# First softmax tiles, key sums and input rests moved between engines in a fused attention and two-layer kernel

**Trace summary.** How to read it: one execution, slowest core, us unless ns; L and a number is a source line. 1 busy time by engine, 2 the same in 40 slices (tenths; PEclk the granted TensorE clock), 3 DMA queues, 4 the chain that set the end, 5 groups by cost and what they waited for, 6 DMA issues and landing times.

```text
span 1710.2 us, 22756 instructions
## 1 busy us (share of the span) xinstructions
PE 1675.4 (98%) x8376; PEld 1426.6 (83%) x8376; DVE 995.4 (58%) x1572; ACT 565.3 (33%) x1039; POOL 332.2 (19%) x413
## 2 busy tenths in 40 slices
PE   7999999999999999999999998999999999999999
PEld 5888888888888888888888897898888888888888
DVE  7665454364454544544355778657657657666664
ACT  3432222222222222222244444334334333333332
POOL 4513012021020020200134655102102202202000
PEclk9999999999999999999999999999999999999999
DMA  7333112021121111210214534533534544543541
GB/s 194 99 81 85 23 52 54 7 76 30 44 57 37 28 47 41 60 35 10 92 44 154 204 136 138 177 117 112 190 116 113 185 112 117 185 117 111 154 117 63
DMA packets 166766, 163.00 MB, mean 95 GB/s; under 512 B 86080, under 2 KB 102464, under 8 KB 166656
## 3 DMA queue, kind: packets, MB, share of 16 engines
q1 hardware_dynamic: 161136, 143.46, 29.5%
q0 software_dynamic: 5520, 18.09, 2.9%
HBM read 127.93 MB, written 33.55 MB: 94 GB/s over the span
## 4 chain that ended last, share of the span: by engine, by line
PE 89%; DVE 5%; issue 3%; ACT 1%; DMA 1%; SPq 0%; POOL 0%; ACTq 0%
PE y_banks L697 8%; PE h_ps L678 8%; PE h_ps L683 8%; PE h_ps L679 8%; PE y_banks L699 8%; PE y_banks L698 8%; PE h_ps L733 6%; PE h_ps L734 6%; PE h_ps L736 6%; PE y_banks L761 5%; PE y_banks L759 5%; PE y_banks L763 4%; DVE r L972 2%; PE a_banks L763 2%; PE a_banks L761 2%
## 5 line engine op out<-in xcount | busy, mean ns | idle before, releaser
L905 DVE TENSOR_TENSOR act_buf<-h_ps,act_buf 128x512 f32<-128x512 f32 x144 | 99.6, 692 | 357.4 <-ACT act_buf L1106 357.4
L733 PE MATMUL h_ps<-c_hi,w_ring 128*128 128x384 f32 x672 | 227.9, 339 | 20.1 <-DVE h L966 8.2
L1106 ACT ACTIVATE act_buf<-h_ps 128x512 f32<-128x512 f32 x144 | 86.4, 600 | 464.7 <-PE h_ps L683 464.5
L697 PE MATMUL y_banks<-g_hi,wo_hi 128*128 128x512 f32 x576 | 229.3, 398 | 0.0
L678 PE MATMUL h_ps<-x_hi,wi_hi 128*128 128x512 f32 x576 | 229.0, 398 | 0.0
L734 PE MATMUL h_ps<-c_hi,w_ring 128*128 128x384 f32 x672 | 226.6, 337 | 0.0
L679 PE MATMUL h_ps<-x_hi,wi_lo 128*128 128x512 f32 x576 | 225.3, 391 | 0.0
L699 PE MATMUL y_banks<-g_hi,wo_lo 128*128 128x512 f32 x576 | 224.8, 390 | 0.0
L698 PE MATMUL y_banks<-g_lo,wo_hi 128*128 128x512 f32 x576 | 224.6, 390 | 0.0
L972 DVE SCALAR_TENSOR_TENSOR r<-r 128x384 f32<-128x384 f32 x192 | 133.8, 697 | 121.5 <-ACT r L1171 121.3
L736 PE MATMUL h_ps<-c_lo,w_ring 128*128 128x384 f32 x672 | 171.8, 336 | 0.0
(11 more groups left out here) (152 smaller groups left out, 2722.3 us busy)
## 6 DMA issues: line engine op xcount, KB each, us to landing
w_ring<-w_sums SPq DMA_DIRECT2D x280, 256.0 KB, 2.6
w_sums<-w_ring SPq DMA_DIRECT2D x56, 256.0 KB, 2.0
x_raw<-x_scratch SPq DMA_DIRECT2D x6, 1536.0 KB, 8.2
ring<-in_moe_w_out SPq DMA_DIRECT2D x32, 256.0 KB
x_scratch<-y_buf POOLq DMA_DIRECT2D x32, 256.0 KB, 2.7
ring<-in_v SPq DMA_DIRECT2D x56, 144.0 KB
ring<-in_q SPq DMA_DIRECT2D x496, 16.0 KB
ring<-in_k SPq DMA_DIRECT2D x52, 144.0 KB
```

The costliest lines, as they stand in the source:

```text
L697: e.matmul(y_ps[m], wo_hi[:, f, part], hi, start=first, stop=False)
L733: e.matmul(bank, w[:, 0, c, :], c_hi[:, r, c, :], start=opens and c == 0, stop=False, skip_group_check=True)
```

**Starting point.**

| what | value |
|---|---|
| time, median of 3 runs | 1713.51 us (1712.58 to 1713.58) |
| the profiled execution: its time, its span | 1711.95 us, 1710.2 us |
| TensorE matmul busy | 1675.4 us, 98% |
| VectorE, ScalarE, GpSimd busy | 995.4 us (58%), 565.3 us (33%), 332.2 us (19%) |
| chain that ended last, by engine | PE 89%, DVE 5%, issue 3%, ACT 1%, DMA 1% |
| first layer's first matmul starts at | 38.79 us |
| 20 to 40 us: ScalarE busy, VectorE busy | 11.06 us, 16.47 us |
| 40 to 50 us: TensorE busy, granted clock | 7.54 us of 10, 0.83 |
| VectorE's first sum of batch 1's k | starts at 41.67 us, after 3.60 us idle, released by the transfer of k |
| four matmuls of line 683 at full clock, from 47.94 us | 0.92 us |
| VectorE's scalar_tensor_tensor, line 972, 192 of them | median 559 ns, 544 to 2199 |
| 1175 to 1304 us (one superblock of the second layer): TensorE busy | 126.56 us of 129 |

**Task.**

```python
# q, k, v: (8, 8, 576, 64); pool = 8, Sp = 72; w_in (512, 2048), w_out (2048, 512), twice
k_p = k.reshape(B, H, Sp, pool, D).mean(axis=3)
v_p = v.reshape(B, H, Sp, pool, D).mean(axis=3)
scores = (1 / sqrt(D)) * matmul(q, k_p.transpose(0, 1, 3, 2))
attn = exp(scores - max(scores)); attn = attn / (sum(attn) + 1e-09)
x = matmul(attn, v_p).transpose(0, 2, 1, 3).reshape(4608, 512)
h = x @ w1_in;  x2 = (h - tanh(h)) @ w1_out
h = x2 @ w2_in; g = where(h >= 1, h, where(h <= -1, 0, (h + 1) ** 2 / 4))
out = g @ w2_out
```

**Change tried.** For the first four tiles, VectorE forms the maxima, scales and negates them, and ScalarE forms the exponentials straight from PSUM, one head at a time (eight instructions of 128x72), with the maximum as bias and the row sum as a second output; before, VectorE subtracted the maxima, ScalarE did one exponential of 128x576, and VectorE summed the rows. For those tiles ScalarE copies both halves of the transposed P; before, VectorE copied one. Heads 4 to 7 of batch 0's k are summed by TensorE, as eight accumulating matmuls against the identity each, behind the transposes of the first tile of q; VectorE sums heads 0 to 3. The first sum of batch 1's k goes behind tile 3's rest of x in every list. In superblocks 1 to 5 of the second layer the rests 3 to 6 of x's sums go from GpSimd to VectorE, one at the end of the last group and three within the first group of the superblock; GpSimd keeps the differences (form_t).

```diff
...
@@ -250,9 +250,11 @@
...
 
         then("warm", 26)
-        for h in range(H):
+        for h in range(HH):
             then("pool_k", 0, h)
         then("transpose_q", 0)
+        for h in range(HH, H):
+            then("pool_k", 0, h)
         then("pool_v", 0, 0)
         then("warm", 8)
...
@@ -297,9 +299,9 @@
...
         then("split_w_out", 0, 1)
         then("split_w_in", 0, 5)
-        then("pool_k", 1, 0)
         then("attend", 3)
         then("split_w_out", 0, 2)
+        then("pool_k", 1, 0)
         for h in range(2):
             then("pool_v", 1, h)
...
@@ -320,6 +322,8 @@
...
 
+        K_BY_TENSOR = {(0, h) for h in range(HH, H)}
         V_BY_VECTOR = {(0, 1), (0, 2)}
         tenant = [None] * (RING + KC)
...
@@ -423,6 +432,12 @@
...
 
+        def rest_done(sblk, r):
+            if sblk:
+                return s_c_lo["vector"], 3 + R7 * (sblk - 1) + r + 1
+            return (s_c_lo["vector"], r + 1) if r < 3 else (s_c_lo["gpsimd"], r - 2)
         def raw_part(r):
...
@@ -529,8 +544,8 @@
...
                 t0 = 2 * HN * sblk
                 if sblk:
-                    e.wait_ge(s_c_lo["vector"], 3 * sblk)
-                    e.wait_ge(s_c_lo["gpsimd"], 4 * sblk)
+                    e.wait_ge(s_c_lo["vector"], 3)
+                    e.wait_ge(*rest_done(sblk - 1, R7 - 1))
                 else:
                     e.wait_ge(s_x_lo, TILES)
...
@@ -591,14 +606,24 @@
...
             def transpose_k(b):
                 bank = a_ps[0][:, 1, :]
-                e.wait_ge(s_kp, (b + 1) * H)
+                e.wait_ge(*k_pooled(b, H - 1 if b else HH - 1))
                 if b > 0:
                     e.wait_ge(s_pT[1], k_after(b))
                     if b > 1 and k_after(b) % 2 == 0:
                         e.wait_ge(s_x_lo, k_after(b))
-                for m in range(PAIRS):
+                for m in range(PAIRS if b else PAIRS // 2):
                     i = e.transpose(bank[:, m * SP:(m + 1) * SP], k_pool[b][:, m * P:(m + 1) * P], ident[0:SP, 0:SP])
                 i.then_inc(s_kT_ps, 1)
+            def pool_k(b, h):
+                if (b, h) not in K_BY_TENSOR:
+                    return
+                raw, (m, par) = k_raw(b, h), divmod(h, 2)
+                sums = a_ps[0][par * D:(par + 1) * D, 1, m * SP:(m + 1) * SP]
+                e.wait_ge(*k_landed(b, h))
+                for j in range(POOL):
+                    i = e.matmul(sums, raw[0:SP, j * D:(j + 1) * D], ident[0:SP, 0:SP], start=j == 0, stop=j == POOL - 1)
+                i.then_inc(s_kq, 1)
 
             def transpose_q(t):
...
@@ -709,10 +734,8 @@
...
                 else:
                     e.wait_ge(w_in_slot[i % WSLOTS], 16 * loads_until(i))
-                if j == 0 and r < 3:
-                    e.wait_ge(s_c_lo["vector"], 3 * sblk + r + 1)
-                elif j == 0:
-                    e.wait_ge(s_c_lo["gpsimd"], 4 * sblk + r - 2)
+                if j == 0:
+                    e.wait_ge(*rest_done(sblk, r))
                 if r == 0:
                     e.wait_ge(*((s_h12, g) if g else (s_g, STEPS - 1)))
...
@@ -806,6 +829,8 @@
...
         def vector_program(e):
             def pool_k(b, h):
+                if (b, h) in K_BY_TENSOR:
+                    return
                 buf = k_raw(b, h)
                 e.wait_ge(*k_landed(b, h))
...
@@ -840,9 +865,12 @@
...
                 e.wait_ge(s_sc, t + 1)
                 if t >= 2:
-                    e.wait_ge(s_sub, t - 1)
+                    e.wait_ge(s_exp, t - 1)
                 e.reduce_max(maxima, both, AX.X).then_inc(s_max, 1)
                 e.wait_ge(s_max, t + 1)
+                if t < TPB:
+                    e.tensor_scalar(maxima, maxima, -1.0 / (POOL * D ** 0.5), None, ALU.mult).then_inc(s_sub, 1)
+                    return
                 if before(t):
                     e.wait_ge(s_pT_ps, 2 * before(t))
...
@@ -850,23 +878,23 @@
...
             def normalise(t):
                 rows, e3 = row_sum[:, t % 2, :], prob[set_of(t)]
+                n = 3 * t - min(t, TPB)
                 e.wait_ge(s_exp, t + 1)
-                e.reduce_sum(rows, e3, AX.X).then_inc(s_sum, 1)
-                e.wait_ge(s_sum, 3 * t + 1)
+                if t >= TPB:
+                    e.reduce_sum(rows, e3, AX.X).then_inc(s_sum, 1)
+                    n += 1
+                    e.wait_ge(s_sum, n)
                 e.tensor_scalar(rows, rows, 1e-9, float(POOL), ALU.add, ALU.mult).then_inc(s_sum, 1)
-                e.wait_ge(s_sum, 3 * t + 2)
+                e.wait_ge(s_sum, n + 1)
                 e.reciprocal(rows, rows).then_inc(s_sum, 1)
-                e.wait_ge(s_sum, 3 * t + 3)
+                e.wait_ge(s_sum, n + 2)
                 e.tensor_tensor(e3, e3, rows.unsqueeze(2).to_broadcast([P, H, SP]), ALU.mult).then_inc(s_prob, 1)
 
             def transpose_p(t):
+                if t < TPB:
+                    return
                 banks = a_ps[set_of(t)]
                 e.wait_ge(s_pT_ps, 2 * t + 2)
-                if t < TPB:
-                    if before(t):
-                        e.wait_ge(s_pv, before(t))
-                    e.tensor_copy(pT[set_of(t)][0:SP, 1, :], banks[0:SP, 1, :]).then_inc(s_pT[1], 1)
-                    return
                 if t % 2 == 0:
                     e.wait_ge(s_pv, t)
...
@@ -936,7 +964,7 @@
...
 
             def x_sum(sblk, r):
-                if r > 2:
+                if r > 2 and sblk == 0:
                     return
                 e.wait_ge(s_c_hi, R7 * sblk + r + 1)
...
@@ -1000,14 +1028,19 @@
...
                 if ends:
                     x_sum(sblk + 1, 0)
+                if j == 0 and sblk:
+                    x_sum(sblk, 4)
                 activate(g, 0)
                 form_u3(g)
...
                 if ends:
                     x_sum(sblk + 1, 1)
+                if j == 0 and sblk:
+                    x_sum(sblk, 5)
                 form_h21(g)
                 activate(g, 1)
                 if j == 0 and sblk:
+                    x_sum(sblk, 6)
                     store_y2(sblk - 1, 0)
                 form_h22(g)
...
@@ -1017,6 +1050,8 @@
...
                 rest_of_g(g, 2)
                 activate(g, 3)
+                if ends:
+                    x_sum(sblk + 1, 3)
                 if g in (2, 3):
                     split_w_out(1, FC - 4 + g)
...
@@ -1047,6 +1082,18 @@
...
                 flat = prob[set_of(t)].rearrange("p h s -> p (h s)")
                 e.wait_ge(s_sub, t + 1)
+                if t < TPB:
+                    if before(t):
+                        e.wait_ge(s_pT_ps, 2 * before(t))
+                    if t >= 2:
+                        e.wait_ge(s_prob, t - 1)
+                    for h in range(H):
+                        i, at = divmod(h, HH)
+                        done = e.activation(prob[set_of(t)][:, h, :], a_ps[set_of(t)][:, i, at * SP:(at + 1) * SP], ACT.Exp,
+                                            bias=row_max[:, t % 2, h:h + 1], scale=1.0 / (POOL * D ** 0.5),
+                                            accum_out=row_sum[:, t % 2, h:h + 1])
+                    done.then_inc(s_exp, 1)
+                    return
                 e.activation(flat, flat, ACT.Exp, scale=1.0 / (POOL * D ** 0.5)).then_inc(s_exp, 1)
 
...
@@ -1054,6 +1101,10 @@
...
                 if t < TPB:
                     e.activation(pT[set_of(t)][0:SP, 0, :], banks[0:SP, 0, :], ACT.Copy).then_inc(s_pT[0], 1)
+                    e.wait_ge(s_pT_ps, 2 * t + 2)
+                    if before(t):
+                        e.wait_ge(s_pv, before(t))
+                    e.activation(pT[set_of(t)][0:SP, 1, :], banks[0:SP, 1, :], ACT.Copy).then_inc(s_pT[1], 1)
                     return
                 if t % 2 == 0:
...
@@ -1299,7 +1350,7 @@
...
                 elif r == 4:
                     form_t(sblk, 4)
-                if r < 3:
+                if r < 3 or sblk:
                     return
                 e.wait_ge(s_c_hi, R7 * sblk + r + 1)
...
@@ -1321,7 +1372,7 @@
...
                     e.tensor_tensor(b12, b22, b12, ALU.subtract).then_inc(s_t3, 1)
                 else:
-                    e.wait_ge(s_c_lo["vector"], 3 * sblk + 2)
+                    e.wait_ge(*rest_done(sblk, 1))
                     e.tensor_tensor(t_mid[:, :, :], b21, t_mid[:, :, :], ALU.subtract).then_inc(s_t4, 1)
 
...
@@ -1369,8 +1420,6 @@
...
                     add_y(STEPS - 1)
                 if j == 0 and sblk:
-                    for r in (4, 5, 6):
-                        x_sum(sblk, r)
                     store_y2(sblk - 1, 0)
                 if j == 1 and sblk:
...
@@ -1379,7 +1428,7 @@
...
                     form_t(sblk + 1, 3)
                 if j == GP - 1 and sblk + 1 < SB2:
-                    x_sum(sblk + 1, 3)
+                    form_t(sblk + 1, 4)
             store_y2(SB2 - 1, 0)
 
...
```

(12 more changed lines are left out.)

**Forecast.** TensorE, busy for 98% of the span, was taken to bound the kernel. Gains of 8 us at the second layer's seams and 1 us at the start gave 1704.5 us, range 1699 to 1711.

**Outcome.** Faster: a run takes 0.5% less time than it did.

| | before | changed |
|---|---|---|
| time, median | 1713.2 us (6 runs, 1711.68 to 1713.9) | 1703.99 us (6 runs, 1702.21 to 1706.68) |
| ratio to before | 1 | 0.995, 95% interval 0.9937 to 0.9963 |
| profiled execution, its span | 1711.95 us, 1710.2 us | 1706.68 us, 1704.9 us |

The change is 0.5% faster, 9.2 us. The profiled execution of the changed kernel is the longest of its six, 2.7 us above their median, so its trace shows 5.3 us of the gain.

The account below looks back on a forecast made before the run.

Parts of the forecast that it names:

- the main reason it gave: Second layer, five superblock seams: moving GpSimd's rests to VectorE returns 1.6 of 2.2 us of TensorE idle each, 8 us.
- its second term: Prologue: 4.3 us back, against a first layer starting about 3 us later, leaves 1 us of gain.
- 0.5 us given back ahead of h22: Second layer's seams: about 0.5 us given back where the last rest and a copy stand ahead of h22.
- 4.3 us back from tile 3's rest of x: Prologue: a wait of 2.46 us and the half clock behind it, some 1.9 us, both go.
- The later start of the first layer, forecast as 3 us: Prologue: ScalarE's added work and TensorE's sums of k start the first layer about 3 us later.
- exponentials of 128x72 were forecast at 0.22 us by columns: Prologue, ScalarE: eight exponentials cost about 0.22 us each, 1.8 us in place of 0.68.
- the sums of k on TensorE: Prologue: 32 sums, two passes each at roughly 0.06 to 0.08 us, cost 4 to 5 us, partly during waits for q.

**Why the prediction was right, and where two of its terms were wrong.**

The prediction was 1704.5 us and the time 1703.99. It was right in the direction and in the size of the gain, and for the main reason it gave; its account of the start was wrong. That the sum came within 0.5 us is in part luck: its second term, 1 us of gain from the start, was a loss of 3.4 us where it was measured alone.

**The main cause: GpSimd no longer holds up VectorE at the seams of the second layer.** With the four rests of x's sums moved to VectorE and nothing else changed, the kernel took 0.9949 of the time before (0.9933 to 0.9966), 8.7 us less. The forecast had 8 us, 1.6 us at each of five seams. At a seam TensorE waited 2.2 us before and 0.5 us after. What held it was VectorE's scalar_tensor_tensor, 1.8 to 2.2 us while GpSimd worked on SBUF and 0.56 us otherwise. Putting GpSimd operations of the same size back at the seams, on data nobody reads, made that instruction 1.4 to 1.8 us long again and the kernel 15 us slower than the changed one, 9.4 us of it in the second layer by its trace (VectorE still had the rests to do). TensorE's waits there rose from 10.6 to 18.6 us, all of them for VectorE's additions and none for a sum of x. So it is the presence of GpSimd's operations that costs, not the wait for their results.

The Trainium skill, in SBUF — State Buffer, section Who interferes with whom, says that a DVE instruction with two SBUF inputs contends with a GpSimd instruction that reads SBUF, and that one with at most one SBUF input, outside the two-port performance modes, does not contend with GpSimd. The trace agrees: under GpSimd's operations the instructions with both inputs in SBUF took 2.24 and 2.06 us, and the addition with one input in PSUM 0.54 us.

**0.5 us given back ahead of h22: as forecast.** h22 is an addition on VectorE that TensorE waits for in each group. At the seam the last rest (0.95 us) and a copy of y (0.68 us) stand ahead of it in VectorE's list, and TensorE waits 0.5 us for it.

**The step that failed: 4.3 us back from tile 3's rest of x.** The first layer's first product needs that rest, and it stood in VectorE's list behind a sum of k whose input was still on its way. The prediction took the wait of 2.46 us and the half clock after it as gone once the first sum of batch 1's k stands behind that rest. With that move alone the kernel took 0.9991 (0.9981 to 1.0001) of the time before, 0.7 us. The wait was for a transfer of k, and moving the sum does not bring the transfer sooner. VectorE stood before the sum until 43.94 us, now with the subtraction behind it that gives the layer's first g, and TensorE waited 3.35 us for that instead. The term should have been followed to the next thing that VectorE's list gives TensorE.

**The later start of the first layer, forecast as 3 us: a part of it mis-sized.** In four traces with the prologue's changes the layer started 2.1, 3.9, 6.6 and 7.6 us after the 38.79 us of the kernel before; 3 us lies within that spread. One part of the sum was too small: exponentials of 128x72 were forecast at 0.22 us by columns, and each shows as an activation of 0.32 us and a read of the accumulator of 0.2 us, partly overlapped, with one pair every 0.30 us: 2.4 to 2.7 us for a tile, not 1.8. The copies of q and P wait behind them, and TensorE waited 2.69 and 2.31 us where before it had waited 1.43 us for the copy of q and not for one of P. But these waits are much alike in all four traces (2.1 to 2.7 us and 2.3 us), so they do not tell the early starts from the late ones. The granted clock goes with the lateness: from 20 to 40 us it was 1.00 where the layer started 2.1 us later, 0.87 and then 1.00 at 3.9 us, and 0.83 to 0.89 at 6.6 and 7.6 us. As an estimate from these shares, 20 us at 0.84 lose 3.2 us of work at full clock. With the exponentials as before and the other changes kept, the layer started at 40.3 us, against 40.9 us in the changed kernel beside it, so how much of the later start is theirs stays open. So does the share of the sums of k on TensorE: they take 3.63 us (forecast 4 to 5), and the first q landed 2.6 us earlier because four transfers of k were issued behind it.

The Trainium skill, in ScalarE: Activation LUTs, section What ACT_TABLE_LOAD costs, gives an activation with a pointer as bias about 280 ns and 0.833 ns a column, with back-to-back ones overlapping by about 93 ns. That is an estimate of 0.25 us for each of these, and the trace has 0.30 us with the read of the accumulator.

**The net of the start.** Forecast as 1 us of gain, it is a loss where it was measured alone: with the prologue's changes and the rests left on GpSimd the kernel took 1.002 (1.0009 to 1.0031) of the time before, 3.4 us more. On top of the moved rests no loss shows: 0.995 and 0.9941 for the whole, 0.9949 for the rests alone. A part of the later start costs nothing, since k has landed by then: in no trace of the full change did TensorE wait for the first g.

**Why the sum still came out.** The forecast was 9 us of gain; the kernel gained 9.2 us in one set of runs and 9.6 us in a second (1702.59 us against 1712.16). The parts measured alone give 8.7 less 3.4, 5.3 us. These intervals are 2 to 3 us wide on each side, so the missing 4 us may be spread or an effect of the parts on each other; the runs do not settle it. One source of spread is seen in the traces: a superblock takes 126.5 to 130.1 us with the same instructions, by which of VectorE's operations GpSimd's three differences of x meet. Where they stretched the scalar_tensor_tensor and the maximum ahead of h22 to 2.24 and 2.06 us, TensorE waited 2.2 us; where they stretched a maximum and two rests of g later in the list, it did not wait. The second layer took 749.8, 752.6, 756.3 and 759.3 us in the four traces with the rests on VectorE and no work added on GpSimd, and 763.9 to 764.6 us in the three with the rests on GpSimd.

**What to carry to other kernels.**

Where VectorE feeds the engine that bounds the kernel, look in the timeline for its instructions with two SBUF inputs that last several times their median, and see what GpSimd does at that moment; moving GpSimd's work to VectorE can pay even though VectorE then has more to do (its rests took 0.95 us, where GpSimd's took 1.84 us and stretched a neighbour by 1.2 us). A wait for a transfer does not go when the waiting instruction is moved back in an in-order list: it holds whatever stands behind it there. Many small activations with row sums cost more than their columns say (0.30 us each here, not 0.22), and they hold the copies in the same queue; whether that cost this kernel time is not settled. Where one trace and its twin differ by 4 us in the start, as here, compare medians before giving a cause.

**What the runs showed of the hardware.**

- A GpSimd subtraction of 128x768 stretches a VectorE scalar_tensor_tensor of 128x384 on SBUF from 0.56 us to between 1.2 and 2.2 us where the two run together, and a tensor_tensor with both inputs in SBUF from 0.56 to 2.06 us; it leaves one with an input in PSUM at 0.54 us.
- An activation of 128x72 with a row sum shows as two instructions, mostly 0.32 and 0.2 us (up to 0.42 and 0.31), one pair every 0.30 us.
- The same wait lowers TensorE's granted clock in one place and not in another. In the changed kernel's first trace it was 0.84 from 20 to 40 us, with waits of 2.69 and 2.31 us, and 0.87 around one of 2.17 us in the second layer; in its second trace it stayed at 1.00 through waits of 2.1 and 2.3 us in the first 40 us. In the kernel before it stayed at 1.00 from 1036 to 1046 us, around a wait of 2.20 us, and at the seams, with waits of 0.6 to 0.9 us.
